# Group 0 of a gated delta rule in two parts, with its loads, weight splits and group 1's merges moved

### What is the reference?

```python
# attention: batch 4, heads 8, sequence 768, head dimension 48
k_n = k / (norm(k) + 1e-06)
for t in range(S):
    kt, vt, bt = (k_n[:, :, t], v[:, :, t], beta[:, :, t, None])
    y[:, :, t] = einsum('bhd,bhde->bhe', q[:, :, t], state)
    v_old = einsum('bhde,bhd->bhe', state, kt)
    state = state + bt[:, :, :, None] * einsum('bhd,bhe->bhde', kt, vt - v_old)
x = y as (3072, 384)
# first MLP: 384 -> 2048 -> 384, g = h if h >= 1, 0 if h <= -1, else (h + 1)**2 / 4
x = gate1(x @ w_in1) @ w_out1
# second MLP, same sizes: g = h * clip(h + 3, 0, 6) / 6
out = gate2(x @ w_in2) @ w_out2
```

### Which lines change?

Group 0's 32 units go through the merges and the cross products in two parts of 16; the second part's products stand between the update, output and state products of the first. merge_t turns two of four quadrants only. The number and the places of the identity products (keep_busy) change: 36 stand where TensorE waits for the first inverses. SyncE loads the third and fourth weight blocks before chain rows 4 and 5. ScalarE splits weight blocks 0 and 1 earlier, and copies the inverse's first columns (merged_first) after it has served the cross product. Two of group 0's four gram products (k k' of group 2) go in among the first MLP units, and group 1's merges are cut into seven portions there.

```diff
+        PART = [(0, 0, NU // 2), (0, NU // 2, NU), (1, 0, NU)]
+        def columns(bank, k):
+            g, lo, hi = PART[k]
+            return bank[:, QC * lo:QC * hi].rearrange("p (u c) -> p u c", c=QC)
+        def merge_bank(k):
+            return (hbank[0], ybank[1], Q)[k]
+        def turn_bank(k):
+            return (ybank[2], ybank[0], Q)[k]
...
             load_gram(2 * GB)
             load_gram(2 * GB + 1)
             load_norm(2)
-            load_gram(2 * GB + 2)
             load_chain(2)
             load_chain(3)
+            load_gram(2 * GB + 2)
             load_gram(2 * GB + 3)
-            load_gram(2 * GB + 4)
-            load_gram(2 * GB + 5)
+            units_to(2)
             load_chain(4)
             load_chain(5)
+            units_to(5)
+            load_gram(2 * GB + 4)
+            units_to(7)
+            load_gram(2 * GB + 5)
             units_to(LEAD)
             for g in range(1, NG):
...
+            def merge_1(k, blocks=None):
+                g, lo, hi = PART[k]
+                bank = merge_bank(k)
+                blocks = blocks or range(lo, hi)
+                if blocks[0] == lo:
+                    e.wait_ge(x16_rdy, g + 1)
+                    take(bank)
+                for u in blocks:
                     for a in quads:
                         m = e.matmul(bank[a, QC * u:QC * u + QC], KD[g % 2][a, u, :], XH[g % 2][a, u, HC + QC:C],
                                      start=True, stop=True)
-                m.then_inc(m1_mm, 1)
-                filled(bank, m1_sb, g + 1)
...
+            def merge_t(k):
+                g, lo, hi = PART[k]
+                bank = turn_bank(k)
                 take(bank)
-                e.wait_ge(xm_rdy, g + 1)
-                for u in range(NU):
-                    for a in quads:
+                e.wait_ge(xm_rdy, k + 1)
+                for u in range(lo, hi):
+                    for a in quads[::2]:
                         m = e.matmul(bank[a, QC * u:QC * u + QC], XH[g % 2][a, u, HC:C],
                                      ident[a, a.start:a.start + QC], start=True, stop=True)
                 m.then_inc(mt_mm, 1)
...
+            def first_cross_a(k):
+                e.wait_ge(xm_rdy, k + 1)
                 e.wait_ge(gram_sb, 2 * GB)
-                for q in range(GQ):
+                if k:
+                    take(ybank[1])
+                for q in (2 * k, 2 * k + 1):
+                    for i in range(2):
+                        for p in range(NP):
+                            for a in (0, 64):
+                                u = unit_of(q, i, p)
+                                m = e.matmul(coupling(q, HB)[i][a:a + HC, HC * p:HC * p + HC], KO[0][a + HC:a + C, u, :],
+                                             XH[0][a + HC:a + C, u, HC:C], start=True, stop=True)
+                m.then_inc(f_mm, 2)
+                if k:
+                    filled(ybank[1], f_sb, GQ)
...
             e.wait_ge(gram_sb, GB)
-            keep_busy(8, hbank[0])
-            merge_1(0, hbank[0])
-            merge_2(0, hbank[0])
+            keep_busy(36, hbank[0])
             e.wait_ge(gram_sb, 2 * GB)
-            merge_t(0, ybank[2])
-            first_cross_a()
-            keep_busy(8, ybank[1])
+            merge_1(0)
+            keep_busy(7, hbank[1])
+            merge_2(0)
+            keep_busy(3, hbank[1])
+            first_cross_a(0)
+            merge_t(0)
+            keep_busy(6, ybank[1])
             e.wait_ge(mt_raw, GQ)
-            first_cross_b()
-            keep_busy(8, ybank[1])
-            for q in range(0, GQ, 2):
-                for r in (q, q + 1):
-                    update_product(r)
-                gram_to(2 * GB + q, ybank[0])
-                for r in (q, q + 1):
-                    output_and_state(r)
-                gram_to(2 * GB + q + 1, ybank[0])
-                keep_busy(4, ybank[1])
-                if q + 2 < GQ:
-                    for r in (q + 2, q + 3):
-                        state_product(r)
-                for r in (q, q + 1):
-                    transpose_y(r)
-                keep_busy(8, ybank[1])
+            first_cross_b(0)
+            merge_1(1)
+            keep_busy(4, ybank[0])
+            update_product(0)
+            update_product(1)
+            merge_2(1)
+            output_and_state(0)
+            output_and_state(1)
+            merge_t(1)
+            first_cross_a(1)
+            state_product(2)
+            transpose_y(0)
+            state_product(3)
+            transpose_y(1)
+            first_cross_b(1)
+            update_product(2)
+            update_product(3)
+            take(ybank[1])
+            keep_busy(4, ybank[1])
+            output_and_state(2)
+            output_and_state(3)
+            gram_to(2 * GB, ybank[0])
+            keep_busy(6, ybank[1])
+            transpose_y(2)
+            transpose_y(3)
+            gram_to(2 * GB + 1, ybank[1])
+            for i in range(2):
+                units_to(3 + 2 * i)
+                gram_to(2 * GB + 2 + i, state_banks[i])
+                merge_1(2, range(16 * i, 16 * i + 8))
+                units_to(4 + 2 * i)
+                merge_1(2, range(16 * i + 8, 16 * i + 16))
+            for i in range(2):
+                units_to(7 + i)
+                merge_2(2, range(16 * i, 16 * i + 16))
+            units_to(9)
+            merge_t(2)
             e.wait_ge(gram_sb, 3 * GB)
-            for i, merge in enumerate((merge_1, merge_2, merge_t)):
-                units_to(MERGE1[i])
-                merge(1, Q)
             units_to(LEAD - 2)
             cross_a(GQ, True)
...
+            def merged_x(k):
+                g, lo, hi = PART[k]
+                e.wait_ge(m2_mm, k + 1)
+                e.activation(XH[g % 2][:, lo:hi, HC + QC:C], columns(merge_bank(k), k), ACT.Copy, scale=-1.0)\
+                    .then_inc(xm_rdy, 1)
+            def merged_first(k):
+                g, lo, hi = PART[k]
+                e.wait_ge(xm_rdy, k + 1)
                 for a in (0, 64):
-                    m = e.activation(x[a:a + HC, :, 0:HC], x[a:a + HC, :, HC:C], ACT.Copy)
+                    m = e.activation(XH[g % 2][a:a + HC, lo:hi, 0:HC], XH[g % 2][a:a + HC, lo:hi, HC:C], ACT.Copy)
                 m.then_inc(xtm_rdy, 1)
...
@@ -837,26 +917,42 @@
             masked_raw(2, PR[:, 1, :])
             masked_raw(3, Q)
             merged_x(0)
+            first_cross_a(0)
             merged_t(0)
-            first_cross_a()
+            merged_first(0)
             norm(1)
-            first_cross_b()
-            for q in range(0, GQ, 2):
-                update_out(q)
-                update_out(q + 1)
-                gram_out(2 * GB + q, ybank[0])
-                output(q)
-                output(q + 1)
-                gram_out(2 * GB + q + 1, ybank[0])
-                transposed(q)
-                transposed(q + 1)
-                split_w(q // 2)
+            first_cross_b(0)
+            split_w(0)
+            update_out(0)
+            update_out(1)
+            merged_x(1)
+            split_w(1)
+            output(0)
+            merged_t(1)
+            output(1)
+            first_cross_a(1)
+            transposed(0)
+            merged_first(1)
+            transposed(1)
+            first_cross_b(1)
+            update_out(2)
+            update_out(3)
+            output(2)
+            output(3)
+            transposed(2)
+            transposed(3)
+            gram_out(2 * GB, ybank[0])
+            gram_out(2 * GB + 1, ybank[1])
             units_to(3)
+            gram_out(2 * GB + 2, state_banks[0])
+            units_to(5)
+            gram_out(2 * GB + 3, state_banks[1])
             norm(2)
-            units_to(MERGE1[1])
-            merged_x(1)
-            units_to(MERGE1[2])
-            merged_t(1)
+            units_to(8)
+            merged_x(2)
+            units_to(9)
+            merged_t(2)
+            merged_first(2)
             units_to(LEAD - 2)
             cross_a(GQ)
...
@@ -1154,35 +1251,38 @@
             norm(0)
             for n in range(steps(0)):
                 inv_step(0, n)
+            norm_half(1, 0)
             merge_1(0)
-            fill_share(1, 0.01)
-            norm_half(1, 0)
             norm_half(1, 1)
             norm_root(1)
+            fill_share(1, 0.01)
             norm(1)
-            for q in range(0, GQ, 2):
-                at0 = (0.50, 0.80)[q // 2]
-                for r in (0, 1):
-                    fill_share(1, at0 + 0.03 * r)
-                    state(q + r)
-                if q + 2 < GQ:
-                    for r in (2, 3):
-                        fill_share(1, at0 + 0.03 * r)
-                        state_product(q + r)
-                for r in (0, 1):
-                    fill_share(1, at0 + 0.12 + 0.03 * r)
-                    transposed(q + r)
+            merge_1(1)
+            for r in (0, 1):
+                fill_share(1, 0.20 + 0.03 * r)
+                state(r)
```

(143 more changed lines are left out.)

### What does the profiler show before the change?

How to read it: one execution, slowest core, us unless ns; L and a number is a source line. 1 busy time by engine, 2 the same in 40 slices (tenths; PEclk the granted TensorE clock), 3 DMA queues, 4 the chain that set the end, 5 groups by cost and what they waited for, 6 DMA issues and landing times.

```text
span 1085.8 us, 27093 instructions
## 1 busy us (share of the span) xinstructions
PE 1030.5 (95%) x12112; PEld 842.1 (78%) x12112; DVE 637.1 (59%) x1178; ACT 475.4 (44%) x900; POOL 110.4 (10%) x86
## 2 busy tenths in 40 slices
PE   6598789899999999999999999999999999999998
PEld 6487667777777777787787788888888888888886
DVE  7455598868776875777343455644544545444443
ACT  6245555555455555444544366432322332232322
POOL 1203223300000001000000044300000000000000
PEclk8689899999999999999999999999999999999999
DMA  8036454666666555565565488100000000000000
GB/s 312 4 120 219 156 209 151 217 232 180 189 175 196 174 166 154 158 174 165 167 182 150 133 289 273 34 1 0 30 1 30 1 30 1 1 30 1 30 1 29
DMA packets 44051, 129.21 MB, mean 119 GB/s; under 512 B 5408, under 2 KB 6048, under 8 KB 43936
## 3 DMA queue, kind: packets, MB, share of 16 engines
q1 hardware_dynamic: 43936, 127.49, 37.2%
HBM read 110.17 MB, written 17.30 MB: 117 GB/s over the span
## 4 chain that ended last, share of the span: by engine, by line
PE 86%; DVE 5%; ACT 4%; issue 2%; DMA 2%; SPq 0%; POOL 0%; ACTq 0%; DVEq 0%
PE ybank L1386 7%; PE ybank L1391 7%; PE ybank L1387 7%; PE ybank L574 5%; PE HB L559 5%; PE HB L560 4%; PE HB L561 4%; PE ybank L575 4%; PE ybank L579 4%; PE HB L1372 4%; PE HB L1373 4%; PE HB L1371 4%; PE Q L506 2%; DMA wraw<-w_mlp 2%; PE PR L1373 2%
## 5 line engine op out<-in xcount | busy, mean ns | idle before, releaser
L1465 DVE SCALAR_TENSOR_TENSOR gf<-ua,ub 128x512 f32<-128x512 f32 x96 | 66.5, 693 | 196.0 <-ACT ub L1424 196.0
L574 PE MATMUL ybank<-ghi,wpair 128*128 128x512 f32 x240 | 101.5, 423 | 10.2 <-DVE ghi L1117 7.4
L559 PE MATMUL HB<-xhi,wpair 128*128 128x512 f32 x240 | 100.0, 417 | 0.0
L1114 DVE TENSOR_TENSOR gf<-ua,HB 128x512 f32<-128x512 f32 x80 | 54.5, 681 | 74.4 <-ACT ua L802 73.9
L560 PE MATMUL HB<-xlo,wpair 128*128 128x512 f32 x240 | 94.9, 395 | 0.0
L561 PE MATMUL HB<-xhi,wpair 128*128 128x512 f32 x240 | 94.8, 395 | 0.0
L575 PE MATMUL ybank<-ghi,wpair 128*128 128x512 f32 x240 | 94.7, 394 | 0.0
L1423 ACT ACTIVATE ua<-HB 128x512 f32<-128x512 f32 x48 | 28.7, 598 | 141.4 <-PE HB L1373 141.4
L800 ACT ACTIVATE ua<-HB 128x512 f32<-128x512 f32 x80 | 47.7, 596 | 95.7 <-PE HB L561 95.3
L1470 DVE TENSOR_TENSOR glo<-gf,ghi 128x512 fp32r<-128x512 f32 x112 | 85.2, 761 | 3.9
L1386 PE MATMUL ybank<-ghi,w2hi 128*128 128x512 f32 x216 | 84.1, 389 | 0.0
(11 more groups left out here) (223 smaller groups left out, 2313.0 us busy)
## 6 DMA issues: line engine op xcount, KB each, us to landing
wpair<-wsplit SPq DMA_DIRECT2D x160, 384.0 KB, 3.2
kc<-chain_in SPq DMA_DIRECT2D x24, 896.0 KB, 6.5
wraw<-w_mlp SPq DMA_DIRECT2D x32, 384.0 KB, 5.0
wsplit<-wpair SPq DMA_DIRECT2D x16, 768.0 KB, 5.3
kblk<-k_block SPq DMA_DIRECT2D x6, 768.0 KB, 6.2
out_t<-x SPq DMA_DIRECT2D x6, 768.0 KB, 3.3
kg<-gram_in SPq DMA_DIRECT2D x16, 256.0 KB, 3.3
x<-gram_in SPq DMA_DIRECT2D x2, 768.0 KB, 6.1
```

What stands on the lines that cost most here:

```text
L559: e.matmul(hbank[F % 2][:, :], wh[:, 0, c], xhi[x][:, k, :], start=k == 0, stop=False)
L574: e.matmul(ybank[k][:, :], wh[:, 1, c], ghi[F % 2][:, :], start=f == 0, stop=False)
L1465: e.scalar_tensor_tensor(gi[:, :], ua[i][:, :], 6.0, ub[i][:, :], ALU.min, ALU.mult)\
```

### How long did it take before?

| | before |
|---|---|
| time, median of 3 runs | 1095.81 us (1093.64 to 1100.32) |
| profiled execution: its time, its span | 1087.66 us, 1085.8 us |
| TensorE busy | 1030.5 us, 95% |
| VectorE busy | 637.1 us, 59% |
| ScalarE busy | 475.4 us, 44% |
| GpSimd busy | 110.4 us, 10% |
| mean granted TensorE clock | 0.978 |
| DMA traffic | 129.21 MB, 119 GB/s |

### What was expected?

TensorE was taken to set the pace from group 0's half inverses to the first update product (32.9 us, clock 0.58). Sum: 1095.8 - 10 (group 0) - 6 (MLP's start), about 1080 us, range 1067 to 1090.

### Did it help?

New time over old: 1.0042, so close to no change.

| | before | after |
|---|---|---|
| time, median of 20 runs (lowest to highest) | 1092.34 us (1085.93 to 1101.11) | 1096.36 us (1093.18 to 1102.15) |
| ratio after to before, 95% interval | | 1.0042 (1.0023 to 1.0060) |
| profiled execution: time, span | 1087.66 us, 1085.8 us | 1098.33 us, 1096.5 us |
| mean granted TensorE clock | 0.978 | 0.968 |

The kernel became slower by 0.4%, some 4 us; 16 us faster had been forecast. The two profiled executions lie 10.7 us apart, since the one of the kernel before was among its quickest; the ratio is what counts, and the traces are read for where stretches differ.

The account below looks back on a forecast made before the run.

Parts of the forecast that it names:

- 10 us from group 0 in two parts: Group 0, half inverses to first update product: half the units first, some 16 us shorter, second half partly paid later; net 10 us.
- 6 us from the MLP's start: 100 to 125 us, TensorE idle 6.9 us: earlier third weight block load and group 1's merges in portions take back 6 us.
- strongest way to the other side: VectorE, busy 44.91 of 50 us from 160 to 210 us, finishes group 1's inverse too late, holding merges and state: 1100 us.
- only change place: The two gram products that leave group 0 were said only to change place; no time was given for them.
- The first half: Group 0 before the first update product: merges 13.6 to about 7 us, turn and cross 11.1 to 4, rest 8.1 to 5.
- the second part's 10 to 12 us: Second half of group 0's units, 450 products or so between the update products at 22 to 27 ns; half taken to fall into waits.

### Why was the prediction wrong?

The forecast was 1080 us, 16 us faster: 10 us from group 0 in two parts and 6 us from the MLP's start. Measured was a ratio of 1.0042, 4 us slower.

**The main cause of the slower time is VectorE's inverse for group 2, which the change starts later.** A rule spreads its steps over the MLP gates (the gating of one hidden block on ScalarE and VectorE): it says what share of the work is to be done by each point of the list. In a line that the diff above does not hold, the change moves the start of that rule from 5.4 to 5.0 steps of the chain ahead of the group and leaves its end. So the inverse is further behind at each gate: its first step came at 132.3 us for 122.9 in the kernel before, its second at 140.8 for 130.4. When VectorE comes to gate 12, at 204.1 us, steps of 1.85 and 1.23 us are left, which the kernel before does ahead of gate 11 (at 191.8 and 192.6 us). With one of 1.90 us they lie between that gate's parts and ahead of the state update, and TensorE stands for 3.77 us at 207.5 to 211.3 us. The granted clock then reads 0.5 until 217 us. A fuller VectorE is not the reason: from 160 to 210 us it is busy for 42.23 of 50 us, and for 44.91 in the kernel before. With this constant alone put back the kernel takes 1089.84 us, 0.9987 of the kernel before (0.9958 to 1.0015) where the change had 1.0042 (1.0023 to 1.0060), some 6 us less. The five hidden blocks from gate 11 to gate 16 then take 42.84 us for 48.75 (43.88 in the kernel before). Every run with 5.0 took 48.7 to 50.5 us there, every run with 5.4 took 42.8 to 43.9.

**What the prediction missed.** Its sum has no term for the later start of group 2's inverse. Its strongest way to the other side was put on the right engine, but on the wrong group: it named group 1's inverse. What it said of the two gram products leaving group 0, that they "only change place", held. They are what group 2's inverse reads, but in the changed kernel the second is copied out by 117.5 us, 14.8 us ahead of the inverse's first step. With the constant alone put back, and the products left among the MLP units, that step comes at 119.0 us, earlier than before.

**The 10 us of group 0 were not there.**
- The first half was about right: the update product comes 12.7 us earlier (forecast 16), with 2.4 us between the first inverses and the end of the identity products that TensorE runs ahead of merge 1.
- The step that failed is the one by which half of the second part's 10 to 12 us falls into waits. Its merge 2, turn with first cross, and second cross took 2.9, 5.3 and 3.3 us in the chain of waits, issue pieces among it, 11.5 us in all: the whole of what was estimated. With it, the rest of group 0, from the first update product to the first hidden product, takes 43.2 us for 26.1.
- The clock of that stretch was left out of the sum. The kernel before reads half clock from 34.4 to 61.3 us, where TensorE works for only 17.1 of the 26.9 us, and runs the steps of the chain at full clock (1.00 from 66.3 to 92.4 us). The changed kernel reads half clock from 56.8 to 87.4 us, on those steps, and works for 26.1 us of it: a pair of update products takes 3.65 us there and 2.07 us at full clock, 128 records of output and state 4.25 and 2.2 us, the state products 3.9 and 2.3 us. Over the stretch I estimate about 9 us from these rows, a part of which is also in the 11.5 us above. With ten wide identity products put into group 0's gaps the stretch read 0.87 instead of 0.64 and took 38.2 us for 43.2, 5.4 us of them filler, but its issue pieces fell too, and the whole kernel took 1099.09 us. So the price of the clock is argued from rows, and no run shows it alone. The fall of the clock at 56.8 us lies in an issue piece of 1.99 us, from 55.1 to 57.1 us. The Trainium skill, "TensorE: Matmul & The Clock Gate", section "What's actually happening", says that the throttled state is the default and activity releases it. The trace agrees in part: the clock is back at 1.0 from 87.5 us on, in work without a gap since 81.0 us, but it stayed at 0.5 through work without a gap from 70.1 to 79.6 us.
- 2.6 us more went to the end of group 1's inverse, which VectorE did between the last two low parts of y while the first hidden product waited. With it moved behind them the wait was 0.4 us, but the kernel took 1095.12 us (1.0039): the lead of 3.8 us was gone one gate later, where group 1's merge 2 then met an issue piece of 4.2 us, as it met one of 4.5 us with the wide identity products. So a lead from group 0 can be lost among the merges behind gate 3; no run takes that away.

With group 0 back in one part and all else changed, the kernel takes 1092.47 us (1.0008); with the constant put back too, and VectorE's step between group 1's merges 1 and 2 done one gate earlier, 1085.43 us (0.9964), against 0.9987 in two parts with the constant alone put back. So the split costs 0.2 to 0.3%, 2.5 to 4 us, with intervals that overlap, where 10 us of gain were forecast. How that divides between the clock and the second part's products in the chain stays open.

**The 6 us of the MLP's start are partly there.** The load of the third weight block no longer stands in the chain, and with group 0 in one part the gate of hidden block 3 comes 9 us earlier than before (111.0 for 120.3 us). By gate 5 that is gone (133.6 for 132.0 us), because group 1's merges, the same products in smaller portions, come after gate 3 now; in the changed kernel merge 2 waits there 3.2 us for a VectorE step. Doing that step one gate earlier gave 1094.85 us, no gain: 1.8 us of the wait came back as issue, and the next gate took 2.6 us longer. What remains, with the split and the late start both undone and that step earlier, is 0.36%, 4 us (0.9938 to 0.9989), where 6 us were forecast. It includes the halved turn and the new order of loads and weight splits, which were not undone one by one.

### What carries over to other kernels?

When a chain of steps on one engine is spread over slots, follow its end as well as its start: here one constant of the spreading rule started a long VectorE chain 9.4 us later, and its last steps came back as a TensorE wait some 75 us behind that. When a product moves, compare the time of its copy with that of the first step that reads it before blaming the move; here 14.8 us lay between. Price an earlier stage by the moment the next long stage starts, not by its own length, and look at which instructions run in the half-clock stretch before and after. Work said to fall into waits needs waits in the rows that are long enough, between the right instructions, and with instructions supplied in time.

### What did the runs show of the hardware?

- Half clock cost small products much of what it cost larger ones. 128 records of 32x32x16 merges took 1.19 us at full clock (in the kernel after, at 129.2 us, 9.3 ns each) and 1.91 us at half (in the kernel before, at 41.6 us, 14.9 ns each); 64 records of 64x64x48 took 2.07 and 3.65 us. The half clock of the kernel before was cheaper for another reason: TensorE stood for 9.8 of its 26.9 us.
- In streams of small products issue pieces came about every 128 matmul records: in the kernel after 127 records lie between the pieces at 51.4 and 55.1 us, 127 to the next at 60.1 us, and 127 to the one at 64.5 us. These four took 0.3 to 2.0 us. Ten wide identity products in group 0 brought its issue pieces, from 33 to 100 us, from 8.7 to 5.6 us, with 12.4 us of wide products in place of 2.0 us of narrow ones.
